# Linear attention followed by two mixture-of-experts layers: attention's last step in chunks, and the moves of routing work beside it

### What does this kernel compute?

```python
def _attn_ref(q, k, v):
    gamma = 1.0 - 2.0 ** (-5.0 - np.arange(H, dtype=np.float32))
    for t in range(S):
        state = gamma[None, :, None, None] * state + np.einsum('bhd,bhe->bhde', k[:, :, t], v[:, :, t])
        y[:, :, t] = scale * np.einsum('bhd,bhde->bhe', q[:, :, t], state)
    return y

def _moe_ref(x, w_skip, w_gate, w1, w2):
    do_compute = x @ w_skip > 0
    out = x.copy()
    xc = x[do_compute]
    logits = xc @ w_gate
    e_idx = np.argmax(logits, axis=1)
    probs = np.exp(logits - logits.max(-1, keepdims=True))
    probs /= probs.sum(-1, keepdims=True) + 1e-09
    gate_w = probs[np.arange(len(xc)), e_idx]
    for e in range(E):
        mask = e_idx == e
        y[mask] = gate_w[mask, None] * (np.maximum(xc[mask] @ w1[e], 0.0) @ w2[e])
    out[do_compute] = xc + y
    return out

def _moe2_ref(x, w_gate, w1, w2, capacity):
    # routing and gates as above, for all rows; the first `capacity` rows of each expert are kept
    h = np.maximum(np.einsum('ecd,edf->ecf', disp, w1), 0.0)
    y = np.einsum('ecf,efd->ecd', h, w2)
    out[i] = gate_w[i] * y[expert_idx[i], pos[i]]      # 0 for a row that was not kept
```

### What does the change do?

The last attention step is taken apart by chunk: each chunk's outputs have a PSUM bank of their own, a semaphore increment, a copy by ScalarE and a turning matmul that waits for that copy alone. The last pair's part of the logits is no longer copied to SBUF: VectorE sums the three earlier parts beforehand and adds the last one from PSUM (ps_r), and ScalarE's copy of the rows from ps_r now comes behind that addition. The four transposes of the second layer's routing weights (turn_w) move from behind the filler matmuls to ahead of the last turning matmuls. The gates of the first layer are computed behind find_ids instead of ahead of it, from exponentials held in a tile of their own (ex1). GpSimd waits for the stored rows before it waits for the ids, waits for `turned` once instead of three times ahead of the late ids, and at the end waits for the older stores ahead of the last scatter. TensorE's wait for w_copied moves behind map_first.

```diff
--- before.py
+++ after.py
...
@@ -136,6 +136,7 @@
         best = sb("best", [P, G])
         top = sb("top", [P, G])
         ex = sb("ex", [P, G, E])
+        ex1 = sb("ex1", [P, G, E])
         hot = sb("hot", [P, G, E])
         hot_b = sb("hot_b", [P, G, E], BF16)
         over = sb("over", [P, MAXW])
@@ -216,6 +217,9 @@
             ps_r = ps("ps_r", [P, 512], att)
 
 
+        def last_out(c):
+            return (ps_o[:, 0:P], ps_s[:, STEPS % 2, 0, 0:P], ps_u[:, 0:P])[c]
+
         with ExitStack() as first_layer:
             w_wide = sb("w_wide", [P, E, DM], at=first_layer)
             product = sb("product", [P, E, DM], at=first_layer)
@@ -589,9 +593,9 @@
             with pool.Fori(0, win.reg) as r:
                 jobs = jobs_of(r)
                 late = jobs[E + SPLIT:]
-                hold(pool, ids_ready[0], r + 1)
                 for i in range(4):
                     pool.wait_ge(rows_stored[i], 16 + 16 * B)
+                hold(pool, ids_ready[0], r + 1)
                 for job in jobs[0:4]:
                     gather_first(job)
                 pool.wait_ge(extra_stored, 32)
@@ -605,11 +609,11 @@
                     elif ahead < E + SPLIT:
                         gather_idle(jobs[ahead])
                     scatter_first(job, r * E + (job.at + 1))
-                hold(pool, ids_ready[1], r + 1)
                 for a in range(2):
                     hold(pool, yo_free[a], r * 176 + 64)
+                hold(pool, turned, late[0].n)
+                hold(pool, ids_ready[1], r + 1)
                 for job in late[0:3]:
-                    hold(pool, turned, late[0].n)
                     gather_late(job)
                 hold(pool, dropped_found, r + 1)
                 for g in range(G):
@@ -630,15 +634,16 @@
                             scatter_late(done, t)
                 last = late[E - 1]
                 nc.gpsimd.drain()
+                for a in range(2):
+                    hold(pool, next_free[a], r * 64 + 64)
+                hold(pool, idle_stored, r * 32 + 32)
+                hold(pool, dropped_stored, r * 192 + 192)
+                hold(pool, yo_free[0], r * 176 + 176)
                 hold(pool, block_scaled, r + 1)
                 scatter_late(last, 0)
                 hold(pool, y_taken, last.n + 2)
                 scatter_late(last, 1)
-                for a in range(2):
-                    hold(pool, yo_free[a], r * 176 + 176)
-                    hold(pool, next_free[a], r * 64 + 64)
-                hold(pool, idle_stored, r * 32 + 32)
-                hold(pool, dropped_stored, r * 192 + 192)
+                hold(pool, yo_free[1], r * 176 + 176)
                 pool.sem_inc(all_stored, 1)
 
 
@@ -656,6 +661,13 @@
                 act.dma_start(x[t0:t0 + HC * P, cols].rearrange("(c p) d -> p c d", p=P),
                              rows[:, half, :, cols]).then_inc(rows_stored[2 * half + pair], 16)
 
+            def copy_last_o():
+
+                n = STEPS - 1
+                for c in range(HC):
+                    act.wait_ge(o_done, STEPS + c)
+                    nc.scalar.copy(o_t[:, n % 2, c * P:(c + 1) * P], last_out(c)).then_inc(o_copied, 1)
+
             def copy_o(n):
                 act.wait_ge(o_done, n + 1)
                 nc.scalar.copy(o_t[:, n % 2, :], ps_o[:, 0:HC * P]).then_inc(o_copied, 1)
@@ -667,7 +679,10 @@
                 if hp == 0 and k >= 2:
 
                     act.wait_ge(logits_copied, k - 1)
-                nc.scalar.copy(lg_parts[:, k % 2, hp], both[:, :, P:]).then_inc(parts_copied, 1)
+                if n == STEPS - 1:
+                    act.wait_ge(logits_copied, 2 * B)
+                else:
+                    nc.scalar.copy(lg_parts[:, k % 2, hp], both[:, :, P:]).then_inc(parts_copied, 1)
 
                 act.wait_ge(rows_stored[2 * half + hp // 2], b * 16 + 16)
                 nc.scalar.copy(rows[:, half, :, hp * P:(hp + 1) * P], both[:, :, 0:P]).then_inc(rows_copied, 1)
@@ -697,7 +712,7 @@
 
                 g0, g1 = ((0, EARLY), (EARLY, G))[part]
                 act.wait_ge(shifted[0], part + 1)
-                nc.scalar.activation(ex[:, g0:g1], below[:, g0:g1], ACT.Exp).then_inc(exp_done[0], 1)
+                nc.scalar.activation(ex1[:, g0:g1], below[:, g0:g1], ACT.Exp).then_inc(exp_done[0], 1)
 
             for dst, src, landed in ((k_in, k_rows, k_landed), (v_in, v_rows, v_landed)):
                 act.dma_start(dst[:, 0, 0:HC].rearrange("p c a d -> p (c a d)"), src[0, 0, :, 0:HC * 2 * D]).then_inc(landed[0], 16)
@@ -708,8 +723,10 @@
                     decay_k(s + 1)
                 if s >= 2:
                     copy_rows(s - 2)
-                if 1 <= s <= STEPS:
+                if 1 <= s < STEPS:
                     copy_o(s - 1)
+                if s == STEPS:
+                    copy_last_o()
                 if s == STEPS:
                     exp_part(0)
 
@@ -872,6 +889,19 @@
                 nc.vector.tensor_reduce(logits[:, k * HC:(k + 1) * HC, 0:NL], lg_parts[:, k % 2].rearrange("p h c n -> p c n h"),
                                         AX_X, ALU.add).then_inc(logits_copied, 1)
 
+            def sum_first_parts(k):
+
+                dve.wait_ge(parts_copied, HP * k + HP - 1)
+                route.step(nc.vector.tensor_reduce(logits[:, k * HC:(k + 1) * HC, 0:NL],
+                                                   lg_parts[:, k % 2, 0:HP - 1].rearrange("p h c n -> p c n h"), AX_X, ALU.add))
+
+            def add_last_part(k):
+
+                both = ps_r[:, 0:HC * (P + NL)].rearrange("p (c w) -> p c w", c=HC)
+                dve.wait_ge(rows_done, STEPS)
+                nc.vector.tensor_tensor(logits[:, k * HC:(k + 1) * HC, 0:NL], logits[:, k * HC:(k + 1) * HC, 0:NL], both[:, :, P:],
+                                        ALU.add).then_inc(logits_copied, 1)
+
             def over_e(x):
                 return repeat(x, 2, E)
 
@@ -901,13 +931,12 @@
                 chain.step(nc.vector.tensor_tensor(hot[:], hot[:], expert, ALU.mult))
                 chain.step(nc.vector.tensor_reduce(tmp2[:], hot[:], AX_X, ALU.min))
 
-            def gates(dst, g0, g1, chain, done, value):
-
-                gs = slice(g0, g1)
+            def gates(dst, exps, chain, done, value):
+
                 dve.wait_ge(done, value)
-                chain.step(nc.vector.tensor_reduce(total[:, gs], ex[:, gs], AX_X, ALU.add))
-                chain.step(nc.vector.tensor_scalar(total[:, gs], total[:, gs], 1e-9, None, ALU.add))
-                chain.step(nc.vector.reciprocal(dst[:, gs], total[:, gs]))
+                chain.step(nc.vector.tensor_reduce(total[:], exps[:], AX_X, ALU.add))
+                chain.step(nc.vector.tensor_scalar(total[:], total[:], 1e-9, None, ALU.add))
+                chain.step(nc.vector.reciprocal(dst[:], total[:]))
 
             def ranks(g0, g1, chain, done):
 
@@ -978,7 +1007,8 @@
             ranks(0, EARLY, route, 1)
             dve.wait_ge(rank_ready[0], 1)
             place(slots0, P, rank, range(0, EARLY), slots_ready[0])
-            sum_logits(2 * B - 1)
+            sum_first_parts(2 * B - 1)
+            add_last_part(2 * B - 1)
             dve.wait_ge(logits_copied, 2 * B)
             choose(EARLY, G, route)
             dve.wait_ge(hot_ready[0], 2)
@@ -986,7 +1016,6 @@
             ranks(EARLY, G, route, 2)
             dve.wait_ge(rank_ready[0], 2)
             place(slots0, P, rank, range(EARLY, G), slots_ready[0])
-            gates(gate, 0, G, route, exp_done[0], 2)
 
             def split(job, c):
 
@@ -1104,7 +1133,7 @@
 
             def idle_gates(chain):
 
-                gates(gate2, 0, G, chain, idle_exp, r + 1)
+                gates(gate2, ex, chain, idle_exp, r + 1)
                 gate_parts(gate2, chain)
                 nc.vector.tensor_tensor(idle_carried[:], repeat(vals[:], 3, SPLIT), repeat(idle_in[:], 2, NV), ALU.mult
                                         ).then_inc(idle_carried_ready, 1)
...
@@ -1185,6 +1214,7 @@
                 chain = Chain(dve, body_link, r, BODY_STEPS)
                 dve.wait_ge(slots_mapped[0], r + 1)
                 find_ids(1, slot_id0, ids_ready[0], chain)
+                gates(gate, ex1, chain, exp_done[0], 2)
                 gate_parts(gate, chain)
                 carry_gates(carried_g, hot_b[:], gates_carried[0])
                 dve.wait_ge(gates_mapped[0], r + 1)
@@ -1306,6 +1336,27 @@
                                      v_in[:, hp, half * HC + c].rearrange("p a d -> p (a d)"), start=True, stop=True)
                 last.then_inc(updates_done, 1)
 
+            def last_outputs():
+
+                n = STEPS - 1
+                p, hp, c0 = n % 2, n % HP, (n % (2 * HP) // HP) * HC
+                pe.wait_ge(probs_done, n + 1)
+                for c in range(HC):
+                    for a in range(2):
+                        last = pe.matmul(last_out(c)[a * D:(a + 1) * D], v_in[:, hp, c0 + c, a, :], probs[:, p, a, c, :],
```

(43 more changed lines are left out.)

### What did one profiled run look like?

The page is one execution under the profiler, slowest core; times in us unless marked ns, Lnnn a source line. Parts: engine busy times, 40 slices in busy tenths (PEclk is TensorE's granted clock), DMA queues, the critical chain, the costliest instruction groups (busy, mean ns, idle before and its releaser), DMA issues.

```text
span 389.7 us, 7547 instructions
## 1 busy us (share of the span) xinstructions
PE 375.5 (96%) x2864; PEld 340.5 (87%) x2864; DVE 267.0 (68%) x517; ACT 171.4 (44%) x217; POOL 100.0 (26%) x82
## 2 busy tenths in 40 slices
PE   4999999989999999999999999999999999999994
PEld 3888888778999899889989989989989899898983
DVE  2877778573999899999886748664484636647340
ACT  2344543525245324533533556545444655446410
POOL 1010000140341334142505888603022130010202
PEclk9999999999999999999999999999999999999999
DMA  7999999279999999999902289977666476430100
GB/s 278 354 378 383 322 339 317 57 256 406 388 388 389 391 375 362 328 341 354 348 2 79 72 296 314 358 265 263 183 242 244 156 260 216 134 132 1 54 0 36
DMA packets 56675, 98.04 MB, mean 252 GB/s; under 512 B 8628, under 2 KB 20788, under 8 KB 56512
## 3 DMA queue, kind: packets, MB, share of 16 engines
q1 hardware_dynamic: 46480, 82.90, 60.0%
q0 software_dynamic: 5088, 11.05, 8.3%
q10 hardware_dynamic: 5072, 3.61, 3.2%
HBM read 89.58 MB, written 12.68 MB: 262 GB/s over the span
## 4 chain that ended last, share of the span: by engine, by line
PE 94%; DMA 2%; ACT 1%; issue 1%; DVE 0%; POOL 0%; SPq 0%; ACTq 0%; POOLq 0%; DVEq 0%
PE ps_h L1426 40%; PE ps_y L1461 31%; PE ps_s L1293 4%; PE ps_u L1305 3%; PE ps_r L1339 3%; PE ps_o L1326 3%; PE ps_y L1473 3%; PE ps_t L1395 3%; PE ps_o L1318 2%; DMA table<-in_consts 1%; DMA xg<-x_rows,slot_id 1%; PE ps_h L1281 1%; PE ps_e L1386 0%; ACT o_t L661 0%; POOL out L582 0%
## 5 line engine op out<-in xcount | busy, mean ns | idle before, releaser
L994 DVE TENSOR_TENSOR w_lo<-raw,w_hi 128x2048 fp32r<-128x2048 f32 x48 | 109.2, 2286 | 22.0 <-ACT w_hi L735 21.7
L735 ACT CAST w_hi<-raw 128x2048 fp32r<-128x2048 f32 x48 | 90.7, 1905 | 6.9 <-PE ps_y L1461 6.0
L1426 PE MATMUL ps_h<-x_f,raw 128*128 128x128 f32 x768 | 89.0, 276 | 0.8 <-ACT x_f L740 0.8
L1426 PEld LDWEIGHTS ps_h<-x_f,raw 128*128 128x128 f32 x768 | 88.0, 192 | 1.9 <-issue 1.0
L1005 DVE SCALAR_TENSOR_TENSOR h_lo<-ps_h,h_hi 128x512 fp32r<-128x512 f32 x48 | 33.0, 688 | 56.7 <-ACT h_hi L744 56.7
L1461 PE MATMUL ps_y<-w_hi,h_hi 128*128 128x512 f32 x176 | 71.4, 406 | 0.0
L744 ACT ACTIVATE h_hi<-ps_h 128x512 fp32r<-128x512 f32 x48 | 28.7, 598 | 95.1 <-PE ps_h L1426 95.1
L1461 PE MATMUL ps_y<-w_hi,h_lo 128*128 128x512 f32 x176 | 69.0, 392 | 0.0
L1461 PE MATMUL ps_y<-w_lo,h_hi 128*128 128x512 f32 x176 | 68.7, 390 | 0.0
L538 POOL DMA_INDIRECT xg<-x_rows,slot_id x22 | 33.0, 1498 | 133.8 <-issue 79.0
L1461 PEld LDWEIGHTS ps_y<-w_hi,h_lo 128*128 128x128 f32 x176 | 33.1, 188 | 7.2
(11 more groups left out here) (181 smaller groups left out, 411.6 us busy)
## 6 DMA issues: line engine op xcount, KB each, us to landing
raw<-in_moe_w SPq DMA_DIRECT2D x64, 1024.0 KB, 7.6
q_t<-in_q_cols SPq DMA_DIRECT2D x16, 192.0 KB, 6.0
k_t<-in_k_cols SPq DMA_DIRECT2D x16, 192.0 KB, 6.2
x_rows<-rows ACTq DMA_DIRECT2D x8, 384.0 KB, 6.1
k_in<-in_k_rows SPq DMA_DIRECT2D x15, 192.0 KB, 6.5
v_in<-in_v_rows SPq DMA_DIRECT2D x15, 192.0 KB, 6.5
w_wide<-w_next SPq DMA_DIRECT2D x1, 2048.0 KB, 14.7
table<-in_consts SPq DMA_DIRECT2D x3, 192.0 KB, 5.1
```

Source lines behind the costliest of these rows:

```text
L735: nc.scalar.copy(w_hi[c], raw[:, 4 * job.par + c, :]).then_inc(hi_done[c], 1)
L994: nc.vector.tensor_tensor(w_lo[c], raw[:, 4 * job.par + c, :], w_hi[c].bitcast(F32), ALU.subtract).then_inc(lo_done[c], 1)
L1426: last = pe.matmul(dst, wt[:, kk * QF + fb * P:kk * QF + (fb + 1) * P], xt[:, kk, :], start=(kk == 0 and z == 0), stop=(kk == KD - 1 and z ...
```

### What were the times without the change?

| | |
|---|---|
| median of 3 runs | 391.01 us (390.54 to 391.88) |
| profiled execution, its own time | 391.54 us |
| its span in the profile | 389.7 us |
| granted TensorE clock | 0.998 of full speed |
| TensorE matmuls busy | 375.5 us, 96% |
| TensorE weight loads | 340.5 us, 87% |
| VectorE busy | 267.0 us, 68% |
| ScalarE busy | 171.4 us, 44% |
| GpSimd busy | 100.0 us, 26% |
| DMA | 98.04 MB, mean 252 GB/s |
| chain that ended last | TensorE 94%, DMA 2%, ScalarE 1%, issue 1% |

### Did it help?

New time over old: 0.9955, so close to no change.

The changed kernel takes 389.26 us (median; 388.02 to 389.90) where the kernel before, run beside it, takes 390.90 us (389.94 to 391.88). The ratio of the mean times is 0.9955, 95% interval 0.9944 to 0.9966: 1.76 us less, between 1.3 and 2.2.

What follows compares the result with a forecast made beforehand. TensorE was taken to bound the kernel nearly everywhere except the seam from attention's last step to the first gather. Terms 0.7 + 0.2 + 0.25 + 0.2 = 1.35, say 1.4 us, gave 389.6 us, range 388.6 to 390.8.

Steps and rivals of the forecast that it cites:

- The count of the last experts: Seam after attention's last outputs: count comes 0.4 + 0.44, less a little issue, about 0.7 us earlier.
- a little issue: Unsized deduction from 0.4 + 0.44 us at the count of the last experts, leaving about 0.7 us.
- The filler, not the logits, bounds the count: Ahead of the count: VectorE ready near 72.0 us, ten filler matmuls end near 72.5, so the filler bounds.
- Little of its own: Adding the last logits straight from PSUM gives little by itself, because the filler ends later; no separate size.
- The gates out of the ids' way: Between first map and ids: taking the gates out from before found_id gains another 0.2 us.
- Nothing lost: Behind the ids: moved gates delay the second map, but the gather's 3.80 us covers this; no loss.
- Four waits taken from behind the ids: Ahead of the first gather: GpSimd's four waits no longer stand behind the ids; 0.25 us gained.
- The end: Kernel's end: three or four waits fewer stand behind the last scatter's landing; 0.2 us gained.
- The rival: First gather: last row store takes 6.1 us, gather starts near 77.6, kernel 391.9 us; no chance of its own given.

### Why was the prediction right, and where its sizes were off?

The kernel became 1.76 us faster by the mean times (ratio 0.9955, 0.9944 to 0.9966); the medians went from 390.90 to 389.26 us. The main cause is the shorter path between attention's last outputs and the first gather, in which TensorE and VectorE waited for each other: the first transposes of gathered rows start 1.41 us sooner behind the last outputs (10.06 us instead of 11.47), and the end gives 0.40 more. Without any of the moves of GpSimd's waits the change still measured 1.6 us (1.0 to 2.1); those moves alone measured 0.5 us (0.0 to 1.0, not clear of zero). The prediction was 1.4 us and 389.6 us, with a range of 388.6 to 390.8; the whole interval of the gain lies above the 1.2 us (0.3%) that it took as the bound of "faster".

- **The count of the last experts, predicted 0.7 us earlier: 0.73.** From the end of the last outputs to VectorE's reading of the count it took 4.28 us before and 3.55 after. The path was right, the split not quite. The prediction let the ps_r matmuls (the last turning matmuls) end 0.4 us earlier, added 0.44 for the transposes of the routing weights that leave their place behind the filler, and took 0.1 off for "a little issue". Measured, ps_r ends 0.30 earlier (1.27 us behind the last outputs instead of 1.57): the transposes take 0.53 us in their new place, not 0.44. That 0.1 us, and not issue, is what was to be taken off, so part of the hit on 0.73 is luck. The two parts share one gap: with the transposes put back behind the filler the count came at 3.81, so the chunks alone give 0.47 and the move 0.26 more. Such terms do not add each at its own price.
- **The filler, not the logits, bounds the count: right.** With four filler matmuls of 256 columns instead of five the count came 0.27 us sooner, and TensorE then waited for hot_b, VectorE's one-hot table of the chosen experts. The direct addition from PSUM makes the logits ready 0.46 us sooner, of which the filler hides 0.27; with the last logits copied to SBUF again the count came 0.19 later. "Little of its own" was right.
- **The gates out of the ids' way, predicted 0.2: 0.28 to 0.29.** found_id begins 0.50 us behind the first map's start instead of 0.79, and with the gates put back ahead of it it began 0.29 later and the first transposes 0.28 later.
- **"Nothing lost" behind the ids held, with hardly any room left.** Before, the second filler ended at 79.55 us and the gather landed at 80.61, so TensorE stood idle about 1.1 us. In the changed kernel the filler ends at 78.94 us, and the weight load of the first transposes starts at 78.84, behind a wait of 0.31 us for the gather: the moved gates, the second map and the filler now end within about 0.1 us of the landing. The prediction argued from the flight of 3.80 us alone and did not lay the second filler's 2.3 us into it.
- **Four waits taken from behind the ids, predicted 0.25: 0.15 to 0.17 at the gather, and nothing that was shown to reach the transposes.** The gather starts 1.13 us behind the start of the ids' last instruction, where it was 1.30. But in neither pair of kernels that differ in GpSimd's waits did the first transposes come sooner by it: 11.56 us behind the last outputs with the moves alone against 11.47 before, 10.06 in the changed kernel against 10.07 without the moves. One trace of each cannot show 0.17 us, for the gather's own time, from its start to the transposes, varies by more.
- **The end, predicted 0.2: 0.40.** This term was put at half of its size. From the last scatter's start to the end of the span it took 3.69 us in the two kernels with the old order of the waits and 3.26 to 3.33 us in the six with the new one. The scatter's own issue to landing is 2.5 us in either, so 1.2 us behind the landing became 0.8. By the code five pairs of a wait and an increment moved; the first two could pass while the scatter was in flight, which leaves three behind its landing, by this reading 0.13 us a pair.
- **The rival fell.** This was the way in which the last store of rows, issued hardly earlier, would hold up the gather and make the kernel slower. Issued at 71.0 us, it did not: the gather at 75.2 was released by slot_id, the ids. Had the store landed after the 6.1 us that was the median before, the gather could not have started before 77.

By the trace the path up to the first transposes gives 1.41 us, the end 0.40, and the loop between them takes 0.1 more: the 1.71 us of the two spans. Of the 1.41, 0.73 + 0.29 are the count and the gates, 0.17 the four waits, and 0.22 a gather that took 3.62 us from its start to the transposes instead of 3.84. No term of the prediction stands for the last. From its start to the transposes the gather took 3.48 to 3.68 us in the six kernels with the shorter path and 3.84 and 4.11 in the two without it. Whether that is chance or comes of the change stays open.

The Trainium skill, "DMA: Bandwidth & Descriptors", in its section "Anatomy of one DMA — SWDGE (gpsimd) path", puts such a transfer at about 2.0 us plus its bytes over 436 GB/s, most of the fixed part being the receipt of the write. For the scatter ahead of the last, which moves 0.26 MB (128 rows of 2 KiB), that is an estimate of 2.6 us; the traces before and after have 2.7. For the last scatter, which moves only 0.08 MB, it is an estimate of 2.2 us; both traces have 2.5, so the order of the waits did not change that part. The first gather, as large as the full scatter, takes longer than that sum: 3.5 to 4.1 us from its start to the transposes that wait for it.

In the chain that ended last the same six ps_r matmuls took 0.74 us where TensorE came straight from other matmuls, as behind the transposes and in the attention step before, and 0.98 to 1.01 us where it had stood idle for 0.13 or 0.58 us. So a part of the gain is that the change lets TensorE run through; no run shows how that price depends on the length of the gap. TensorE's wait for w_copied, which the change moved behind the first map, was varied by no run on its own.

### To carry to other kernels

At a seam between two stages, lay every engine's work on one clock from the same event, and look at which of two converging chains ends last; a gap can be filled once, so two changes that fill the same gap are worth less together than the sum of their prices. Wait ahead for what is long done, and put behind the event that sets the end nothing but its own wait: this also holds for the last instructions of a kernel. Work moved under a transfer's flight is free only as long as everything that follows it on the way to the next common instruction, filler included, still ends before the landing.

### What did the hardware show beside this?

A wait already satisfied is not free in GpSimd's queue: four of them ahead of the gather cost 0.15 to 0.17 us, 0.04 each, and moving the pairs of a wait and an increment away from behind the last scatter's landing gave 0.40 us, 0.13 a pair if three of them stood behind it. With four filler matmuls instead of five the granted clock was 0.997 over the span, where ten executions with five had 0.996 to 1.000, and between 70 and 90 us both traces show 1.0, the 2.4 GHz level. So the fifth bought nothing in that run.
